# Attention: v loaded behind q and k, the first v early in the bias stage, mixed rows split between two queues

## The edit

Four things are changed in the order and the issue of transfers; the arithmetic stays.

1. In the bias stage, the mixed rows of steps 32 to 35 go straight from the result buffer into the bias tile by two transfers of 36 KB each. Both were issued by SyncE; now SyncE issues one and GpSimd the other, ahead of GpSimd's first split.
2. The four parts of v of pair 0 are issued in steps 3, 5, 7 and 9 of the bias stage, before it was 22, 24, 29 and 31.
3. In attention, v of pair p is loaded in pair p behind q and k of pair p + 2 and behind a bias reload, ahead of the store of pair p - 3. Before, v of pair p + 1 was the last in pair p's list, so that q and k of pair p + 3 came behind it and behind its wait.
4. A pair's output goes out by two transfers (one per head, over four tiles) where four (one per tile) were used. The last two pairs' mixed rows (8 transfers of 8 KB) were issued by ScalarE in the routing stage, behind its exponential; now GpSimd issues them behind its last additions to the logits.

```diff
@@ bias stage: SyncE, then GpSimd
-                more["mixed rows"](e, s - 32, res[:, s % 4, :])
+                more["mixed rows"](e, s - 32, 0, res[:, s % 4, :])
...
         more["GpSimd"](e)
+        for s in range(32, NS):
+            e.wait_ge(s_ev, sem.at(s_ev, s + 1))
+            more["mixed rows"](e, s - 32, 1, res[:, s % 4, :])
...
-        if step in (22, 24, 29, 31):
-            part = slice(S * (22, 24, 29, 31).index(step), S * (22, 24, 29, 31).index(step) + S)
+        if step in (3, 5, 7, 9):
+            part = slice(S * (step // 2 - 1), S * (step // 2))
             e.dma_start(vv[:, 0, :, :].rearrange("p k d -> p (k d)")[:, part], vt[0, :, part]).then_inc(s_v[0], 16)
...
-    def mixed_rows(e, g, rows):
-
-        for a in range(2):
-            e.dma_start(bias[Q * g + R * a:Q * g + R * a + R, 2 * MIX, :], rows[a:P:H, :]).then_inc(s_bias[MIX], 16)
+    def mixed_rows(e, g, a, rows):
+
+        e.dma_start(bias[Q * g + R * a:Q * g + R * a + R, 2 * MIX, :], rows[a:P:H, :])\
+            .then_inc(s_first if a else s_bias[MIX], 16)
...
     def stored(e):
         for u in range(2):
-            free_to_write(e, u, NPAIR // 2)
+            e.wait_ge(s_st[u], sem.at(s_st[u], 96 * (NPAIR // 2) - 64))
+        e.wait_ge(s_last, sem.at(s_last, 128))
@@ attention: SyncE
         def store(p, u):
             normed(e, p)
-            for t in range(MIX):
-                e.dma_start(xd[bass.ds(wrapped(p) % B * S + P * t, P), bass.ds(wrapped(p) // B * P, P)].rearrange("p (h d) -> p h d", h=2),
-                            xp[:, u, 2 * t:2 * t + 2, 0:64]).then_inc(s_st[u], 16)
+            for h in range(2):
+                e.dma_start(xd[bass.ds(wrapped(p) % B * S, BLK), bass.ds(wrapped(p) // B * P + 64 * h, 64)].rearrange("(t p) d -> p t d", p=P),
+                            xp[:, u, h:2 * MIX:2, 0:64]).then_inc(s_st[u], 16)
             if not (isinstance(p, int) and p >= NPAIR - 2):
-                store_mixed(e, p, u)
+                store_mixed(e, p, u, s_st[u])
...
             next_bias((0,))
+            def next_v():
+                e.wait_ge(s_o, sem.at(s_o, p - 1))
+                sem.apart(e, p)
+                load_v(e, p, u)
...
             next_bias(range(1, SLOTS))
+            past_second(e, p, u, next_v)
             past_third(e, p, lambda: store(p - 3, 1 - u))
-            if from_pair(p, 1) and not (isinstance(p, int) and p == NPAIR - 1):
-                e.wait_ge(s_o, sem.at(s_o, p))
-                sem.apart(e, p)
-                load_v(e, p + 1, 1 - u)
@@ attention: end of GpSimd's part; VectorE's add_bias
         for p in range(NPAIR - 2, NPAIR):
             add_logits(p, p % 2)
+        for p in range(NPAIR - 2, NPAIR):
+            store_mixed(e, p, p % 2, s_last)
...
-            e.wait_ge(s_bias[s], sem.at(s_bias[s], (p // B + 1) * 16 + (112 if s == MIX else 0)))
+            e.wait_ge(s_bias[s], sem.at(s_bias[s], (p // B + 1) * 16 + (48 if s == MIX else 0)))
             sem.apart(e, p)
+            if isinstance(p, int) and p == 0 and s == MIX:
+                e.wait_ge(s_first, sem.at(s_first, 64))
@@ routing: ScalarE
         e.activation(self.ex[:, :, :], self.t0[:, :, :], ACT.Exp).then_inc(self.s_ex, 1)
-        behind_exp(e)
```

More of the change, by code:

```diff
@@ L320, in front_stages @@
     s_wg, s_zero, s_pa = sem("a_wg"), sem("a_zero"), sem.loop("a_pa")
-    s_k0, s_nl = sem("a_k0hi"), sem("a_nl")
+    s_k0, s_nl, s_first, s_last = sem("a_k0hi"), sem("a_nl"), sem("a_firstmix"), sem("a_lastmix")
     s_sp, s_kk, s_qh, s_ql, s_low = sem("a_sp"), sem("a_kk"), sem("a_qh"), sem("a_ql"), sem("a_low")
@@ L534, in normed, with store_mixed @@
             sem.apart(e, p)
-    def store_mixed(e, p, u):
+    def store_mixed(e, p, u, done):
         for g in range(NG):
             e.dma_start(xd[bass.ds(wrapped(p) % B * S + BLK + R * g, R), bass.ds(wrapped(p) // B * P, P)]
[L539 to L545, removed]
+                        .rearrange("r (a d) -> a r d", a=2), xp[Q * g:Q * g + Q, u, 2 * MIX, 0:64]).then_inc(done, 16)
     def free_to_write(e, u, uses):
-        e.wait_ge(s_st[u], sem.at(s_st[u], uses * 128))
+        e.wait_ge(s_st[u], sem.at(s_st[u], uses * 96))
     def stored(e):
         for u in range(2):
-            free_to_write(e, u, NPAIR // 2)
+            e.wait_ge(s_st[u], sem.at(s_st[u], 96 * (NPAIR // 2) - 64))
+        e.wait_ge(s_last, sem.at(s_last, 128))
     def sync(e):
@@ L829, in front_stages @@
     return [(lambda e, first=first, then=then: (first(e), then(e)))
-            for first, then in zip(bias_engines, (sync, tensor, scalar, vector, gpsimd))] + [stored, summed, last_mixed]
+            for first, then in zip(bias_engines, (sync, tensor, scalar, vector, gpsimd))] + [stored, summed]
 class Arena:
@@ L998, in tensor, with scalar @@
         self.idle(e, 10)
-    def scalar(self, e, behind_exp):
+    def scalar(self, e):
         sem, tails = self.sem, NT - NT % 4
@@ L1959, in program @@
         front = front_stages(sem, arena, psum, q, k, v, ww, wg, biasd, xd, ident, rt, small)
-        front_sync, front_tensor, front_scalar, front_vector, front_gpsimd, stored, summed, last_mixed = front
+        front_sync, front_tensor, front_scalar, front_vector, front_gpsimd, stored, summed = front
         ew = ExpertWeights(sem, arena, ew1, ew2)
@@ L1981, in _ @@
             front_scalar(e)
-            route.scalar(e, last_mixed)
+            route.scalar(e)
             ffn.scalar(e, experts.scalar(e, ffn.early_hi))
```

## What the kernel has to compute

```python
def attention(q, k, v, w1, b1, w2):          # 4 batches, 8 heads, 576 positions, 64 wide
    scores = q @ k.T / sqrt(64)
    x = log1p(abs(i - j)) / log1p(max(i, 1))  # bias from a small network
    scores += relu(x * w1 + b1) @ w2          # hidden 32, one bias per head, same for all batches
    attn = softmax(scores)                    # with 1e-9 in the denominator
    return attn @ v
x = attention(...).transpose(0, 2, 1, 3).reshape(2304, 512)
x = moe_top1(x, w_gate, w1, w2)              # 8 experts, each token through its best one
return ffn(rmsnorm(x) , w_gate, w_val, w_out) # silu(g) * val, then w_out
```

## Where the time went without the edit

| what | us |
|---|---|
| median of the timed runs | 1019.44 |
| profiled execution | 1020.83 |
| its span | 1018.8 |
| TensorE / VectorE / ScalarE / GpSimd busy | 962.2 / 766.8 / 420.5 / 226.8 |
| VectorE busy in 150 to 180 us (attention, steady) | 28.63 of 30 |
| TensorE busy in the same stretch | 27.32 of 30 |
| TensorE's granted clock in 60 to 75 / 75 to 90 / 150 to 180 us | 0.64 / 0.73 / 1.00 of full |
| last eviction of the bias stage begins | 61.85 |
| GpSimd begins the split of pair 1's k (line 394) | 59.41 |
| TensorE begins the first scores after pair 0's mixed slot | 73.90 |
| last addition on GpSimd to the logits begins (line 614), takes | 294.45, 0.34 |
| first gather of token rows by GpSimd (line 1334) | 310.02 |
| first products of the experts | 321.33 |

### One profiled run, no edit

How to read it: one execution, slowest core, us unless ns; L and a number is a source line. 1 busy time by engine, 2 the same in 40 slices (tenths; PEclk the granted TensorE clock), 3 DMA queues, 4 the chain that set the end, 5 groups by cost and what they waited for, 6 DMA issues and landing times.

```text
span 1018.8 us, 28397 instructions
## 1 busy us (share of the span) xinstructions
PE 962.2 (94%) x10449; PEld 835.5 (82%) x10450; DVE 766.8 (75%) x1169; ACT 420.5 (41%) x803; POOL 226.8 (22%) x236
## 2 busy tenths in 40 slices
PE   5868989998988999999999999999999999999997
PEld 2346777777778999999999999888888888888996
DVE  8987899999947377575654799786767787767674
ACT  7975666676626255353443433211221122112211
POOL 2035666667504122221210000010010001000101
PEclk9978999999999999999999999999999999999999
DMA  4993568677417755334122700030110011000100
GB/s 146 324 290 139 209 210 293 225 260 253 123 43 256 252 178 199 115 100 173 54 86 63 279 10 1 1 97 1 42 41 0 0 31 42 1 0 1 42 1 31
DMA packets 67148, 117.47 MB, mean 115 GB/s; under 512 B 27324, under 2 KB 36588, under 8 KB 65180
## 3 DMA queue, kind: packets, MB, share of 16 engines
q1 hardware_dynamic: 62796, 103.40, 29.7%
q0 software_dynamic: 4032, 13.37, 3.9%
q10 hardware_dynamic: 272, 0.07, 0.0%
HBM read 91.13 MB, written 25.40 MB: 114 GB/s over the span
## 4 chain that ended last, share of the span: by engine, by line
PE 67%; DVE 2%; issue 1%; ACT 1%; DMA 1%; ACTq 0%; POOL 0%; SPq 0%; POOLq 0%; DVEq 0%
PE psum L1893 28%; PE psum L1901 14%; PE psum L1378 11%; PE psum L1387 11%; PE psum L1364 1%; DMA e_lead<-ew 1%; PE psum L653 1%; DVE f_eg L1846 0%; ACTq L538 0%; PE psum L1427 0%; PE psum L666 0%; DMA x_tokens<-a_xp 0%; DVE f_alo L1833 0%; ACT f_ahi L1803 0%; DVE f_x L1705 0%
## 5 line engine op out<-in xcount | busy, mean ns | idle before, releaser
L1846 DVE RECIPROCAL f_eg<-f_eg 128x512 f32<-128x512 f32 (+1 forms) x60 | 181.6, 3027 | 0.0
L1812 ACT ACTIVATE f_eg<-psum 128x512 f32<-128x512 f32 (+1 forms) x60 | 33.4, 556 | 316.9 <-PE psum L1893 316.9
L759 ACT ACTIVATE a_pr<-a_sc,a_nmax 128x576 f32<-128x576 f32 x144 | 111.6, 776 | 72.8 <-DVE a_nmax L703 72.5
L1893 PE MATMUL psum<-f_x,f_ghi 128*128 128x384 f32 (+2 forms) x480 | 137.9, 368 | 0.4 <-DVE f_x L1705 0.4
L1893 PE MATMUL psum<-f_x,f_vhi 128*128 128x384 f32 (+2 forms) x480 | 137.3, 367 | 0.0
L703 DVE CUSTOM_DVE_ANT_0 a_sc<-psum,a_bias 128x576 f32<-128x576 f32 x144 | 105.5, 736 | 19.2 <-PE psum L519 8.8
L1779 POOL DMA_INDIRECT out<-f_ob,f_cols x18 | 17.7, 985 | 458.0 <-ACT f_ob L1796 318.9
L714 DVE STREAM_TRANSPOSE a_pt<-a_pr 128x576 f32<-128x576 f32 x144 | 109.5, 769 | 0.0
L653 PE MATMUL psum<-a_pt,a_v 32*64 32x144 f32 x4608 | 91.5, 292 | 11.5 <-ACT a_ot L793 6.5
L1893 PEld LDWEIGHTS psum<-f_x,f_ghi 128*128 128x128 f32 x480 | 89.2, 188 | 13.5 <-DVE f_x L1705 0.6
L1893 PEld LDWEIGHTS psum<-f_x,f_vhi 128*128 128x128 f32 x480 | 88.7, 188 | 11.2
(11 more groups left out here) (257 smaller groups left out, 2082.9 us busy)
## 6 DMA issues: line engine op xcount, KB each, us to landing
a_v<-v SPq DMA_DIRECT2D x15, 1152.0 KB, 5.3
e_raw<-ew SPq DMA_DIRECT2D x16, 1024.0 KB, 5.4
bias_ihj<-b_res SPq DMA_DIRECT2D x36, 288.0 KB, 3.4
a_bias<-bias_ihj SPq DMA_DIRECT2D x16, 576.0 KB, 7.1
a_qraw<-q SPq DMA_DIRECT2D x15, 576.0 KB, 6.0
a_kraw<-k SPq DMA_DIRECT2D x15, 576.0 KB, 7.1
xn_t<-e_yn SPq DMA_DIRECT2D x8, 576.0 KB, 3.1
x_tokens<-a_xp SPq DMA_DIRECT2D x64, 64.0 KB
```

What stands on the lines that cost most here:

```text
L759: mm = e.activation(pr[:, w, S * h:S * h + S], sc[:, h, :], ACT.Exp, bias=nmax[:, h:h + 1], scale=-1.0, accum_out=sums[:, u, 2 * s + h:2 * ...
L1812: e.activation(self.eg[:, k % 2, 0:w], self.g_ps[k % 2][:, 0:w], ACT.Exp, scale=-1.0).then_inc(self.s_e, 1)
L1846: e.reciprocal(x, x).then_inc(self.s_c, 1)
L1893: mm = e.matmul(acc[:, 0:width], a, b, start=(q == 0 and i == 0), stop=(q == KD - 1 and i == 2))
```

## Forecast, written ahead of the run

Steady attention was taken as paced by VectorE (busy 28.63 of 30 us) and TensorE (27.32), its start by SyncE. The terms -0.5 + 0.5 - 1.0 + 0.7 = -0.3 us gave 1019.0 us, range 1014.5 to 1023.5.

## Timing with the edit

Slower: a run takes 2.0% more time than it did.

The changed kernel takes 1041.95 us, the median of 4 runs (1037.9 to 1042.75), beside 1019.77 us for the kernel before (4 runs, 1019.36 to 1022.14): a ratio of 1.0205, with a 95% interval of 1.0174 to 1.0236. Its profiled execution took 1042.35 us, with a span of 1040.4 us.

What follows compares the result with a forecast made beforehand.

Steps and rivals of the forecast that it cites:

- v behind the reload: Attention, pairs 3, 7 and 11: v about half a microsecond late each time, plus 0.5 us expected, 1.5 at worst.
- q and k ahead of v: Steady attention: fills GpSimd's 30.4 us wait for k, which is off the path; given 0.5 us of gain.
- The start of attention: Last bias tile about 1.8 us earlier, so VectorE's 1.33 us wait should go; counted as minus 1 us.
- The last transfers on GpSimd: End of attention: at 0.96 us each, lead weights zero to 2 us later, 0.7 expected, passed on to the experts.
- The rival named for the slower side: GpSimd's issues take 1.5 us or more: first split 2 us late, lead weights 3; 1024.5 us; chance of slower 0.26.

## Afterwards

### Why the prediction was wrong

The prediction gave 1019.0 us, with 1014.5 to 1023.5, and the kernel took 1041.95. The main cause of the slowdown is one step of the change: in pairs 3, 7 and 11, where the bias of the next two heads is reloaded, v was put behind four bias slots that SyncE can issue only one by one, as VectorE gives them free. In pair 3, v was then issued at 117.33 us instead of 110.20 and landed 9.8 us later, while TensorE wanted it at 121.0. TensorE waited 6.1 to 6.6 us three times, 19.2 us in all, and came back at about half its clock; the three stretches are 23.35 us longer than before. With v put ahead of these slots, still behind q and k, the kernel took 1018.5 us (ratio 0.9966), and with only v's place changed in the kernel before it took 1044.94 (ratio 1.0220). With 23.35 us in place of the 0.5 that the prediction put there, its sum gives 1041.9 us. That it comes so close is partly luck, as smaller terms missed in both directions.

Point by point:

- **v behind the reload: seen, and mis-sized fifteen times and more.** The prediction named this place and took v to come about half a microsecond late at each reload, 0.5 us in all and 1.5 at worst. The runs showed 7.4 to 8.4 us each. It gives no working for the half microsecond. In the trace of the kernel before, SyncE's last bias issue of pair 3 ended at 119.96 us (119.19 + 0.77) and the products with v began at 124.65, so a load issued at once has 4.7 us left. Against the median landing of a v load, 5.3 us, that is 0.6 us late, close to the forecast. So the term that failed is the landing: behind the bias slots the three loads took 9.8, 9.5 and 9.9 us, which makes them about 5 us late. The trace before had a hint of it, as the first v load of attention, issued right behind the last bias transfers, q and k, landed in 8.7 us.
- **The price of a wait on TensorE: missing.** The prediction counted a late v as its delay alone. After a wait of 6.56 us the granted clock was 0.58 for 4.3 us (0.50 behind the other two), and 96 products took 3.19 us instead of 1.77. With v ahead of the last bias slot only, one of the waits was 1.91 us long, and behind it the clock stayed at 1.00: a short wait cost no more than itself. TensorE at 27.3 of 30 us busy and VectorE at 28.6 had no room to win that back. The Trainium skill (TensorE: Matmul & The Clock Gate, section on HAM oscillation) describes this pattern: a wait for a transfer lowers the clock, and the next run of products starts cold. The trace agrees, with the clock at 1.00 ahead of the wait and 0.58 behind it.
- **q and k ahead of v: right in kind.** GpSimd's wait for k was called off the path, and its removal worth 0.5 us. It fell from 30.4 to 5.8 us, and to 10.2 in the kernel with v behind q and k but ahead of the reload. With all the rest of the change in place, the kernel with v ahead of q and k took 1019.5 us and that with v behind them 1018.5, which can't be told apart. The profiles show one early gap in TensorE's products, which the prediction did not name: 2.38 and 2.54 us in the two kernels with v ahead of q and k, 0.73 to 1.23 us in the four with v behind them.
- **The start of attention: wrong step, gain not shown.** A gain of 1 us was forecast, from the last bias tile no longer making VectorE wait 1.33 us. The tile was issued at 63.19 instead of 65.61 us, but VectorE started earlier too (59.26 instead of 60.19 us) and still waited 1.42 us. Pair 1's first bias addition came at 73.47 to 75.08 us in the four kernels with these parts of the change, and at 75.03 and 75.16 us in the two without, so the gain lies anywhere between nothing and 1.7 us. GpSimd's own four transfers cost it about 0.55 us each, not 1. Its first split began at 62.03 and not at 63.8 us, and nobody waited for it.
- **The last transfers on GpSimd: wrong sign, small.** The prediction took 0.96 us for each, the price of a gather of rows, and expected the lead weights up to 2 us late. Eight plain transfers took 4.83 us, 0.6 each, and the lead weights were issued 8.05 us behind the last addition to the logits instead of 11.38. Only part of it reached the experts: from that addition to their first product it takes 24.77 to 25.78 us in the four kernels with GpSimd's issues and 26.88 and 27.90 in the two with ScalarE's. The lead weights no longer come last then: the chain of work that ends last runs through the gathers of token rows in the changed kernel, and through TensorE's own products of the routing stage in the one with v ahead of the reload.
- **The rival named for the slower side: wrong cause.** It was GpSimd's issues beside a busy VectorE, at 1024.5 us. They took 0.5 to 0.6 us each, with VectorE busy 2.79 of 4 us at the start of attention and 4.45 of 5.5 us in the routing stage. The kernel that kept them and moved only v, ahead of the reload, was not slower than before (1018.5 us).

The lines that bear on the last three points, from the timeline of the changed kernel. The start of attention:

```profile
61.55 0.49 POOL L451 DMA_DIRECT2D a_bias<-b_res  x1 [1.33 <-ACT b_res L248]
62.03 1.16 POOL L397 CAST a_khi<-a_kraw 128x1152 fp32r<-128x1152 f32 x1
...
63.19 0.46 SPq L343 DMA_DIRECT2D a_bias<-bias_ihj  x1
...
69.06 0.76 DVE L706 CUSTOM_DVE_ANT_0 a_sc<-psum,a_bias 128x576 f32<-128x576 f32 x1 [1.42 <-DMA a_bias<-bias_ihj]
```

The routing stage:

```profile
316.83 0.33 POOL L613 TENSOR_TENSOR r_part<-r_part,a_xp 128x72 f32<-128x72 f32 x1 [2.34 <-DVE a_xp L731]
...
317.49 4.83 POOL L541 DMA_DIRECT2D x_tokens<-a_xp  x8 [0.32 <-issue]
...
324.88 0.95 SPq L968 DMA_DIRECT2D e_lead<-ew  x2
```

### What to carry to other kernels

When a load moves behind others in an in-order list of issues, take two times from the trace: when the last wait ahead of its new place ends, and when its data is first used. If the difference is less than the landing time with those transfers in flight, it is late, and a median landing time over the whole kernel is the wrong number to compare with. Price each late load on a busy TensorE as the wait plus, where the wait is long, the half-clock stretch behind it (here 1.4 us more behind 6.56 us, nothing behind 1.91), and look at the rare iterations (here 3 of 16) by themselves, as averages over the stage hide them.

### What the runs showed of the hardware that was not expected

- The landing time of one and the same load of 1152 KB from SyncE hung on what stood ahead of it. In the kernel with v ahead of the bias reload, the loads of pairs 3 to 13, each issued right behind q and k, landed in 7.1 to 8.4 us, and the last two, with no q and k ahead, in 5.2 and 5.6. Bias slots issued behind v made no visible difference: the three loads with them took 7.9 to 8.2 us. Behind four bias slots v took 9.5 to 9.9 us. The Trainium skill (DMA: Bandwidth & Descriptors, section on issuing engines not being separate queues) says that transfers started by SyncE, ScalarE or GpSimd run on the same 16 DMA engines and interleave. These landings, all of loads from SyncE, agree with transfers sharing the engines.
- A plain transfer issued by GpSimd took about 0.6 us (8 of 8 KB in 4.83 us with VectorE busy 4.45 of 5.5 us, the 4 of 36 KB 0.5 to 0.6 us each). A gather by the same engine took 0.95 to 1.45 us in the same stage.
- Waits of 3.32 to 6.56 us on TensorE were followed by a granted clock of 0.50 to 0.58 over some 4 us, and one of 1.91 us by 1.00. Two shorter gaps close together were followed by a lowered clock too: 2.03 and 1.75 us inside the last products of attention by 0.64 in 311.3 to 316 us of the changed kernel, and 1.48 and 1.20 us at the same place in the kernel before by 1.00.
